# Attention and two gated layers on one core: raw weights loaded one by one, the first block's roots taken together, normed rows moved to the first down phase, three products placed among the last attention pieces

## The chip, the core and the metric

The kernel runs on one core of one Trainium2 chip. The metric is the device time of one execution in microseconds, as a median of several runs. The engines are TensorE (PE), VectorE (DVE), ScalarE (ACT), GpSimd (POOL) and SyncE (SP), which here only issues transfers.

## The reference

All arrays are float32: q, k, v of shape (4, 8, 576, 64), s of shape (4, 8, 576), and for each of two layers w_gate and w_val (512, 1536) and w_out (1536, 512).

```python
scores = scale * q @ k.T                    # per batch and head, 32 heads
cum    = cumsum(maximum(s, 0))
bias   = -(cum[:, None] - cum[None, :])
scores = where(causal, -1e9, scores + minimum(bias, 0))
attn   = softmax(scores) @ v                # -> x, 2304 tokens x 512
xn     = x / sqrt(mean(x * x) + 1e-6) * rms_g
y      = (silu(xn @ w_gate) * (xn @ w_val)) @ w_out
out    = (silu(y @ w2_gate) * (y @ w2_val)) @ w2_out
```

## The kernel before

**Attention.** The 32 heads go in 16 pairs, each pair in five query tiles, so 80 units. One list, `order`, is written out by hand, and every engine walks through it and executes its share of each entry, in that order. In the list `S` is the scores of a unit on PE (DVE evicts them with the bias and a row minimum, line 880), `M` the causal mask on POOL, `E` the exponential on ACT, `N` the division on POOL, `T` a transpose of the probabilities on PE with an ACT copy, `PV1` and `PV0` the products with v, `SQ` the sum of squares of x on POOL, `Q` the transposes of q and k. SP issues, at a pair p's second score unit, the next pair's `cum_tail` (one buffer) and `cum_bc` (two buffers), which carry the bias. `LW` loads raw weights: at entry 30, in the first pair, it loads four blocks at once, eight transfers of 256 KB.

**Norm.** For one of the three blocks of tokens `t` and a half `h` of 384 tokens, `R2` (or `R`) sums the squares on PE with a matrix of ones and takes the root on ACT, `RV2` (or `RV`) takes the reciprocal on DVE in four parts of 96 columns, and `XN` multiplies four row tiles per half on DVE (line 908). Before, the roots of block 0 and 1 stand in the attention at three places, those of block 2 in the first step phase, and the 16 `XN` of blocks 1 and 2 also there. A root on ACT between exponentials or tanh costs a table load each way.

**Layers.** Three blocks times two layers give six phases. A phase first has a step phase of 12 iterations with seven products each (`P1` to `P7`, six matmuls per product, a Strassen-like scheme in a split of float32 into a high and a low part), then a down phase with 288 matmuls over 10 of the 12 hidden tiles (`D`, `d`) and the rest in `DL`. Operands are split by `XW` (blocks of x: ACT high, DVE low at line 827, DVE differences at line 842), `WA`, `WS`, `WB` (weights: POOL sums, ACT high, DVE line 955 and POOL line 790 low). In an iteration DVE executes, in a row, lines 977, 955 (twice), 1007, 967, 987, then the norm pieces if any, then 992, 997, 1000. In the down phase DVE line 819 and POOL line 718 make the low parts that each PE piece waits for.

**Banks.** `a_ring`, `b_bank`, `c_ring` name the PSUM banks of the products; banks 4, 5, 0, 1 hold the scores during the attention, banks 6, 7, 2, 3 the ring of transposes.

## Time and profile before

| what | value |
| --- | --- |
| median of 3 runs | 1102.88 us (1102.82 to 1103.8) |
| the profiled execution | 1104.51 us, its span 1102.7 us |
| mean granted TensorE clock | 0.986 |
| busy PE, DVE, ACT, POOL | 95%, 71%, 56%, 66% of the span |
| DMA | 81 GB/s over the span |
| instructions | 19046 |

The span runs from the first to the last instruction of the core. Three stretches matter for the change: the attention (from 0 to 252.81 us, where the first product starts), the first step phase (to 355.95 us) and the first down phase. All later phases repeat the same step and down work without the norm.

### The profile page before, as it was taken

The numbers are of one execution on the slowest core, as the hardware profiler recorded it, in microseconds if no ns is written. First come the engines' busy times: TensorE is split into PE (matmuls) and PEld (weight loads), VectorE is DVE, ScalarE is ACT, GpSimd is POOL, SyncE is SP. The second block draws the span as 40 slices with busy tenths as digits, with TensorE's granted clock in tenths as the row PEclk, the third lists the DMA queues.
The fourth block names the chain that finished last, engine by engine and source line by source line (L and its number), as shares of the span: only waits on it lengthen the run. The fifth ranks groups of instructions, "written<-read, shape, count | busy, mean of one in ns | idle before, by whom it ended". The sixth has DMA issues, their size and how long they took to land.

```text
span 1102.7 us, 19046 instructions
## 1 busy us (share of the span) xinstructions
PE 1042.4 (95%) x5884; PEld 924.9 (84%) x5884; DVE 777.8 (71%) x1441; ACT 613.1 (56%) x1322; POOL 723.7 (66%) x830
## 2 busy tenths in 40 slices
PE   7699988879989999999999999999999999999998
PEld 3465655547888999997799999999879999999987
DVE  6567668875899457878578754888857776488752
ACT  4477776864645445555356553565545564365633
POOL 3477757688775927869468783687845868358731
PEclk9899989989999999999999999999999999999999
DMA  7655534301212311232312231122241223212111
GB/s 153 175 141 129 139 106 119 97 13 39 78 58 78 96 39 42 75 92 72 124 40 77 77 96 58 39 77 73 82 134 39 76 63 96 73 39 72 64 58 58
DMA packets 153618, 89.71 MB, mean 81 GB/s; under 512 B 62190, under 2 KB 135918, under 8 KB 153518
## 3 DMA queue, kind: packets, MB, share of 16 engines
q1 hardware_dynamic: 148718, 87.30, 27.7%
q10 hardware_dynamic: 4800, 1.18, 0.6%
q8 instruction: 49, 0.80, 0.3%
q14 instruction: 51, 0.42, 0.1%
HBM read 83.67 MB, written 4.79 MB: 80 GB/s over the span
## 4 chain that ended last, share of the span: by engine, by line
PE 61%; DVE 9%; issue 2%; POOL 1%; ACT 1%; DMA 0%; DVEq 0%; ACTq 0%; POOLq 0%
PE psum L1316 41%; PE psum L1193 20%; DVE b_sp L827 1%; DVE x_t L908 1%; DVE u_sp L819 1%; DVE x_t L842 1%; DVE u_raw L1000 1%; DVE a_sp L955 1%; DVE u_gate_val L987 1%; DVE th L997 1%; DVE u_gate_val L977 1%; DMA out<-u_gate_val 0%; DVE u_raw L1007 0%; DVE gate L967 0%; ACT wo_sp L1023 0%
## 5 line engine op out<-in xcount | busy, mean ns | idle before, releaser
L1316 PE MATMUL psum<-b_sp,a_sp 128*128 128x384 f32 x3024 | 533.5, 335 | 10.7 <-DVE u_gate_val L977 5.9
L1316 PEld LDWEIGHTS psum<-b_sp,a_sp 128*128 128x128 f32 x3024 | 522.8, 188 | 20.5 <-DVE u_gate_val L977 9.6
L718 POOL TENSOR_TENSOR wo_sp<-raw,wo_sp 128x512 fp32r<-128x512 f32 x72 | 108.1, 1508 | 100.4 <-ACT wo_sp L1023 100.4
L819 DVE TENSOR_TENSOR u_sp<-u_raw,u_sp 128x768 fp32r<-128x768 f32 x72 | 107.7, 1496 | 78.0 <-ACT u_sp L1031 77.3
L1193 PE MATMUL psum<-wo_sp,u_sp 128*128 128x512 f32 x648 | 149.0, 390 | 4.1 <-DVE u_sp L819 3.4
L1193 PE MATMUL psum<-u_sp,wo_sp 128*128 128x384 f32 x864 | 150.3, 334 | 0.0
L1193 PEld LDWEIGHTS psum<-u_sp,wo_sp 128*128 128x128 f32 x864 | 149.9, 188 | 0.0
L790 POOL TENSOR_TENSOR a_sp<-s,a_sp 128x512 fp32r<-128x512 f32 x72 | 101.2, 1405 | 70.6 <-ACT a_sp L1119 70.6
L1193 PEld LDWEIGHTS psum<-wo_sp,u_sp 128*128 128x128 f32 x648 | 121.2, 188 | 31.1 <-DVE u_sp L819 4.8
L777 POOL TENSOR_TENSOR s<-raw 128x256 f32<-128x256 f32 x72 | 77.0, 1070 | 81.3 <-DVE a_sp L955 81.3
L1067 ACT ACTIVATE probs<-probs,neg_max 128x576 f32<-128x576 f32 (+2 forms) x144 | 82.9, 579 | 41.2 <-DVE neg_max L880 41.0
L1151 ACT ACTIVATE th<-gate 128x384 f32<-128x384 f32 x72 | 37.8, 525 | 109.4 <-DVE gate L967 109.4
L790 POOL TENSOR_TENSOR a_sp<-raw,a_sp 128x512 fp32r<-128x512 f32 x72 | 98.4, 1367 | 0.0
L1249 PE MATMUL psum<-ident,probs 128*128 128x128 f32 x400 | 74.0, 297 | 25.1 <-issue 14.2
L750 POOL TENSOR_SCALAR probs<-probs,rden 128x576 f32<-128x576 f32 (+2 forms) x144 | 80.2, 568 | 25.1 <-DVE rden L889 24.6
L1249 PEld LDWEIGHTS psum<-ident,probs 128*128 128x128 f32 x400 | 48.1, 149 | 54.2 <-issue 50.4
L1023 ACT ACTIVATE wo_sp<-raw 128x512 fp32r<-128x512 f32 x72 | 45.1, 626 | 74.7 <-PE psum L1193 74.6
L1059 ACT ACTIVATE pt_f<-psum 128x384 f32<-128x384 f32 (+3 forms) x160 | 64.9, 429 | 29.5 <-PE psum L1249 27.7
L955 DVE TENSOR_TENSOR a_sp<-raw,a_sp 128x512 fp32r<-128x512 f32 x72 | 81.0, 1125 | 0.0
L967 DVE TENSOR_TENSOR gate<-psum,p 128x384 f32<-128x384 f32 x72 | 39.9, 555 | 49.3 <-PE psum L1316 48.0
L880 DVE CUSTOM_DVE_ANT_0 probs<-psum,cum_bc 128x512 f32<-128x512 f32 (+3 forms) x128 | 57.5, 486 | 23.5 <-POOL cum_bc L740 17.1
L782 POOL TENSOR_TENSOR s<-raw 128x256 f32<-128x256 f32 x72 | 68.5, 952 | 5.6
(93 smaller groups left out, 1459.8 us busy)
## 6 DMA issues: line engine op xcount, KB each, us to landing
raw<-in_moe_w_gate SPq DMA_DIRECT2D x72, 256.0 KB, 3.0
raw<-in_moe_w_val SPq DMA_DIRECT2D x72, 256.0 KB, 3.4
raw<-in_moe_w_out SPq DMA_DIRECT2D x72, 256.0 KB, 2.9
cum_bc<-cum_scratch SPq DMA_DIRECT2D x16, 512.0 KB, 9.3
out<-u_gate_val SPq DMA_DIRECT2D x18, 256.0 KB, 2.0
cum_tail<-cum_scratch SPq DMA_DIRECT2D x15, 288.0 KB
k_raw<-in_k SPq DMA_DIRECT2D x32, 128.0 KB, 2.9
q_raw<-in_q SPq DMA_DIRECT2D x28, 128.0 KB, 2.7
```

Source lines behind the costliest of these rows:

```text
L718: nc.gpsimd.tensor_tensor(wo_sp[n % WO_RING][:, LO, :], raw_tiles("wo", n), wo_sp[n % WO_RING][:, HI, :].bitcast(FP32), ALU.subtract).then ...
L750: nc.gpsimd.tensor_scalar(x, x, rden[slot][:, hh:hh + 1], 1.0, ALU.mult, ALU.mult).then_inc(norm_done, 1)
L777: nc.gpsimd.tensor_tensor(s3, raw_block(n, "A11"), raw_block(n, "A21"), ALU.subtract).then_inc(s_made, 1)
L782: nc.gpsimd.tensor_tensor(s2_flat, raw_block(n, "A21"), raw_block(n, "A11"), ALU.subtract).then_inc(s_made, 1)
L790: nc.gpsimd.tensor_tensor(a_blocks(n, LO, first, last), src, a_blocks(n, HI, first, last).bitcast(FP32), ALU.subtract).then_inc(wb_lo_done, 1)
L819: nc.vector.tensor_tensor(us[:, LO, :], u_raw(ph, f), us[:, HI, :].bitcast(FP32), ALU.subtract).then_inc(u_lo_done, 1)
L955: nc.vector.tensor_tensor(a_blocks(n, LO, first, last), src, a_blocks(n, HI, first, last).bitcast(FP32), ALU.subtract).then_inc(wa_lo_done, 1)
L1059: nc.scalar.activation(dst, src, ACT.Copy).then_inc(act_taken, 1)
L1067: nc.scalar.activation(x, x, ACT.Exp, bias=neg_max[slot][:, col:col + 1], scale=-1.0, accum_out=den[slot][:, hh:hh + 1]).then_inc(exp_done, 1)
L1193: mm = nc.tensor.matmul(o, lhs, rhs, start=start and (w, x) == PASSES[0], stop=stop and (w, x) == PASSES[-1])
L1249: mm = nc.tensor.transpose(psum[:, bank, x * P:(x + 1) * P], probs[slot][:, o + kb * P:o + kb * P + P], ident[:, :])
L1316: mm = nc.tensor.matmul(psum[:, bank, 0:W], a_sp[n % GV_RING][:, w, A_PLACE[a_name], kt, :], b_sp[:, B_PLACE[b_name], x, kt, :], start=fre ...
```

## The change

The four raw blocks are loaded one after the other, behind the second score units of pairs 4 to 7. The two roots of block 0 stand together in pair 9 (counted from 0), followed by the reciprocals, `XN` of block 0, `XW` and the first weights at every sixth entry, which ends some two and a half pairs before the attention does. Blocks 1 and 2 have all their roots (`R`) in iterations 1 and 2 of the first step phase, their 16 reciprocals one or two per iteration behind it, in a free part of `x_t`, and their 16 `XN` two per piece in the first down phase. `P1`, `P5` and `P2` of iteration 0 move in among the last pair's entries. The buffers `gate1`, `p1`, `th0` lie where q and k lay, and bank roles are exchanged (4, 0, 6 and 1, 7), so that these three products meet banks of the scores, not of the ring.

```diff
@@ step_order
-            scale = [("R", last, h, 0) for h in range(2)] + [("RV", last, h, c) for h in range(2) for c in range(RV_PARTS)]
-            scale += [("XN", t, h, c) for t in (1, last) for h, c in HALF_ROWS]
...
+            if ph == 0 and j in (1, 2):
+                for h in range(2):
+                    yield "R", j, h, 0
...
-            if ph == 0 and j:
-                yield from scale[3 * j - 3:3 * j]
+            if ph == 0 and j > 1:
+                for n in range(4 * RV_PARTS * (j - 2) // (FT - 2), 4 * RV_PARTS * (j - 1) // (FT - 2)):
+                    yield "RV", 1 + n // (2 * RV_PARTS), n // RV_PARTS % 2, n % RV_PARTS
@@ phase_order
+        scale = normed_rows(1) + normed_rows(2) if ph == 0 else []
...
+            yield from scale[2 * f:2 * f + 2]
@@ order
-    order.insert(30, ("LW", 0, 0, 0))
+    for n in range(RAW_RING):
+        order.insert(order.index(("S", LW_PAIR + n, FULL - 1, 0)) + 1, ("LW", n, 0, 0))
...
-    among(BATCH_PAIRS - 1, 16, 8, scaled((0, 0)))
-    among(2 * BATCH_PAIRS - 1, 16, 8, scaled((0, 1), (1, 0)) + normed_rows(0))
-    among(3 * BATCH_PAIRS - 1, 16, 7, scaled((1, 1)) + first)
+    first = [("RV2", 0, h, c) for h in range(2) for c in range(RV_PARTS)] + normed_rows(0)
+    first += [("XW", 0, n, 0) for n in range(8)] + [(x, 0, n, 0) for x, n in (("WA", 0), ("WS", 0), ("WB", 0), ("WA", 1), ("WS", 1))]
+    among(2 * BATCH_PAIRS - 1, 16, 1, [("R2", 0, h, 0) for h in range(2)])
+    among(2 * BATCH_PAIRS - 1, 22, NORM_APART, first)
+    AHEAD = (("P1", 12), ("P5", 8), ("P2", 5))
+    for x, behind in AHEAD:
+        mlp.remove((x, 0, 0, 0))
+        order.insert(len(order) - behind, (x, 0, 0, 0))
@@ SP
-                    for k in range(RAW_RING):
-                        load_raw(k)
+                    load_raw(a)
@@ banks
-    a_ring, b_bank, c_ring, spare = (4, 6, 0), 5, (7, 1), (2, 3)
+    a_ring, b_bank, c_ring, spare = (4, 0, 6), 5, (1, 7), (2, 3)
```

The end of the attention on PE, where line 1249 is a transpose, 1257 `PV0`, 1267 `PV1` and 1316 a product (before):

```order
L1231 MATMUL psum<-k_f,q_f 128x128 x2
L1257 MATMUL psum<-pt_f,v_f 64x256 x2
L1257 MATMUL psum<-pt_f,v_f 64x128 x2
L1249 MATMUL psum<-ident,probs 128x128 x18
L1267 MATMUL psum<-pt_f,v_f 64x320 x6
L1267 MATMUL psum<-pt_f,v_f 64x192 x2
L1267 MATMUL psum<-pt_f,v_f 64x64 x2
L1249 MATMUL psum<-ident,probs 128x128 x2
L1257 MATMUL psum<-pt_f,v_f 64x256 x2
L1257 MATMUL psum<-pt_f,v_f 64x128 x2
L1316 MATMUL psum<-b_sp,a_sp 128x384 x102
L1278 MATMUL psum<-sq_sum,ones 128x384 x2
```

The same place in the changed kernel, with transposes at line 1262, `PV0` at 1270, `PV1` at 1280, products at 1332 and the sums for the roots at 1294:

```order
L1262 MATMUL psum<-ident,probs 128x128 x8
L1332 MATMUL psum<-b_sp,a_sp 128x384 x6
L1262 MATMUL psum<-ident,probs 128x128 x3
L1332 MATMUL psum<-b_sp,a_sp 128x384 x6
L1262 MATMUL psum<-ident,probs 128x128 x7
L1332 MATMUL psum<-b_sp,a_sp 128x384 x6
L1280 MATMUL psum<-pt_f,v_f 64x320 x6
...
L1332 MATMUL psum<-b_sp,a_sp 128x384 x54
L1294 MATMUL psum<-sq_sum,ones 128x384 x2
L1332 MATMUL psum<-b_sp,a_sp 128x384 x42
L1294 MATMUL psum<-sq_sum,ones 128x384 x2
```

Three products of six matmuls stand between the last transposes, and there are two pairs of sums in the step phase where there was one.

One iteration of the first step phase on DVE (before), from line 1007, the eviction of `P4`, to line 977:

```order
L1007 SCALAR_TENSOR_TENSOR u_raw<-psum,th 128x384
L967 TENSOR_TENSOR gate<-psum,p 128x384
L987 TENSOR_TENSOR u_gate_val<-psum,u_gate_val 128x384
L908 SCALAR_TENSOR_TENSOR x_t<-x_t,g_col,sq_sum 128x384 x3
L992 SCALAR_TENSOR_TENSOR th<-th,gate 128x384
L997 SCALAR_TENSOR_TENSOR th<-th,u_gate_val 128x384
L1000 SCALAR_TENSOR_TENSOR u_raw<-u_gate_val,th 128x384
L977 TENSOR_TENSOR u_gate_val<-psum,u 128x384
```

An iteration there on DVE in the changed kernel:

```order
L1021 SCALAR_TENSOR_TENSOR u_raw<-psum,th 128x384
L981 TENSOR_TENSOR gate<-psum,p 128x384
L1001 TENSOR_TENSOR u_gate_val<-psum,u_0 128x384
L917 RECIPROCAL x_t<-x_t 128x96 x2
L1006 SCALAR_TENSOR_TENSOR th<-th,gate 128x384
L1011 SCALAR_TENSOR_TENSOR th<-th,u_gate_val 128x384
```

Three multiplications have become two short reciprocals, or one.

The start of the first down phase on DVE in the changed kernel, with the low part of the hidden tiles at line 835, the weights' at 971 and `XN` at 924:

```order
L835 TENSOR_TENSOR u_sp_2<-u_raw,u_sp_2 128x768
L971 TENSOR_TENSOR a_sp<-raw,a_sp 128x512
L924 SCALAR_TENSOR_TENSOR x_t<-x_t,g_col 128x384 x2
L835 TENSOR_TENSOR u_sp_0<-u_raw,u_sp_0 128x768
L971 TENSOR_TENSOR a_sp<-s,a_sp 128x256
L924 SCALAR_TENSOR_TENSOR x_t<-x_t,g_col 128x384 x2
L835 TENSOR_TENSOR u_sp_1<-u_raw,u_sp_1 128x768
```

Behind each low part that PE waits for, two multiplications have come to stand.

## Rows read from the trace of the kernel before

**Rows 1.** Page, part 2: granted TensorE clock in 40 slices, in tenths

```profile
PEclk9899989989999999999999999999999999999999
```

**Rows 2.** Windows: start:end, length, busy PE, PEld, DVE, ACT, POOL, clock, DMA

```profile
227.97:252.81 24.84, 17.62 (x101) 11.07 (x100) 14.01 (x39) 13.63 (x39) 22.09 (x31) 0.79 0.00 0
252.81:355.95 103.14, 93.78 (x511) 87.53 (x509) 87.62 (x130) 52.94 (x110) 74.01 (x70) 1.00 0.21 62
355.95:406.06 50.11, 50.11 (x290) 50.11 (x290) 23.71 (x22) 21.35 (x33) 33.32 (x26) 1.00 0.28 84
...
546.66:634.57 87.91, 87.91 (x506) 87.21 (x505) 66.22 (x103) 50.47 (x104) 59.43 (x58) 1.00 0.22 67
```

**Rows 3.** Timeline of pair 1's end: start, duration, engine, line [idle before, releaser]

```profile
35.05 0.54 SPq L631 DMA_DIRECT2D cum_tail<-cum_scratch  x1
...
44.65 0.32 POOL L730 TENSOR_TENSOR cum_tail<-cum_tail,mask_t 128x64 f32<-128x64 f32 x1 [10.60 <-DMA cum_tail<-cum_scratch]
```

**Rows 4.** Timeline of DVE: a mark per pair, the eviction of its first scores

```profile
25.02 0.52 DVE L880 CUSTOM_DVE_ANT_0 probs<-psum,cum_tail,neg_max 128x288 f32<-128x288 f32 x1 [0.19 <-DVE neg_max L880]
45.84 0.52 DVE L880 CUSTOM_DVE_ANT_0 probs<-psum,cum_tail,neg_max 128x288 f32<-128x288 f32 x1 [0.19 <-DVE neg_max L880]
...
83.47 0.52 DVE L880 CUSTOM_DVE_ANT_0 probs<-psum,cum_tail,neg_max 128x288 f32<-128x288 f32 x1 [0.19 <-DVE neg_max L880]
...
98.72 0.52 DVE L880 CUSTOM_DVE_ANT_0 probs<-psum,cum_tail,neg_max 128x288 f32<-128x288 f32 x1 [0.19 <-DVE neg_max L880]
...
135.49 0.52 DVE L880 CUSTOM_DVE_ANT_0 probs<-psum,cum_tail,neg_max 128x288 f32<-128x288 f32 x1 [0.19 <-DVE neg_max L880]
...
154.19 0.52 DVE L880 CUSTOM_DVE_ANT_0 probs<-psum,cum_tail,neg_max 128x288 f32<-128x288 f32 x1 [0.19 <-DVE neg_max L880]
...
195.85 0.52 DVE L880 CUSTOM_DVE_ANT_0 probs<-psum,cum_tail,neg_max 128x288 f32<-128x288 f32 x1 [0.19 <-DVE neg_max L880]
...
211.41 0.52 DVE L880 CUSTOM_DVE_ANT_0 probs<-psum,cum_tail,neg_max 128x288 f32<-128x288 f32 x1 [0.19 <-DVE neg_max L880]
...
227.97 0.52 DVE L880 CUSTOM_DVE_ANT_0 probs<-psum,cum_tail,neg_max 128x288 f32<-128x288 f32 x1 [0.19 <-DVE neg_max L880]
```

**Rows 5.** Timeline: the pair of roots in the first step phase, PE and ACT

```profile
273.60 1.45 PE L1278 MATMUL psum<-sq_sum,ones 128*128 128x384 f32 x4
276.00 1.28 ACT L1071 ACT_TABLE_LOAD   x1
277.30 1.05 ACT L1071 ACTIVATE sq_sum<-psum,eps_col 128x384 f32<-128x384 f32 x2
```

**Rows 6.** Timeline: pair 8's mark, and its product PV1 on PE

```profile
122.68 0.52 DVE L880 CUSTOM_DVE_ANT_0 probs<-psum,cum_tail,neg_max 128x288 f32<-128x288 f32 x1 [0.18 <-DVE neg_max L880]
...
137.64 2.27 PE L1267 MATMUL psum<-pt_f,v_f 128*64 128x320 f32 x20
```

**Rows 7.** Timeline of the attention's end: POOL's sums and low parts of weights

```profile
242.14 0.72 POOL L777 TENSOR_TENSOR s<-raw 128x256 f32<-128x256 f32 x1
...
249.83 1.26 POOL L790 TENSOR_TENSOR a_sp<-s,a_sp 128x512 fp32r<-128x512 f32 x1
```

**Rows 8.** Timeline of DVE in the first step phase

```profile
292.50 1.96 DVE L901 RECIPROCAL sq_sum<-sq_sum 128x96 f32<-128x96 f32 x3
299.81 0.54 DVE L1007 SCALAR_TENSOR_TENSOR u_raw<-psum,th 128x384 f32<-128x384 f32 x1
...
309.91 2.94 DVE L908 SCALAR_TENSOR_TENSOR x_t<-x_t,g_col,sq_sum 128x384 f32<-128x384 f32 x3
...
344.01 0.54 DVE L1007 SCALAR_TENSOR_TENSOR u_raw<-psum,th 128x384 f32<-128x384 f32 x1
345.41 1.13 DVE L908 SCALAR_TENSOR_TENSOR x_t<-x_t,g_col,sq_sum 128x384 f32<-128x384 f32 x2
```

**Rows 9.** Timeline of DVE in the second step phase, an iteration's two waits

```profile
437.86 0.56 DVE L967 TENSOR_TENSOR gate<-psum,p 128x384 f32<-128x384 f32 x1 [0.42 <-PE psum L1316]
438.90 0.56 DVE L987 TENSOR_TENSOR u_gate_val<-psum,u_gate_val 128x384 f32<-128x384 f32 x1 [0.48 <-PE psum L1316]
```

More of the change, by code:

```diff
@@ L201, in among @@
             at += apart
-    def scaled(*rows):
-        return [("R2", t, h, 0) for t, h in rows] + [("RV2", t, h, c) for t, h in rows for c in range(RV_PARTS)]
-    def normed_rows(t):
-        return [("XN", t, h, c) for h, c in HALF_ROWS]
-    among(BATCH_PAIRS - 1, 16, 8, scaled((0, 0)))
-    first = [("XW", 0, n, 0) for n in range(8)] + [(x, 0, n, 0) for x, n in (("WA", 0), ("WS", 0), ("WB", 0), ("WA", 1), ("WS", 1))]
-    among(2 * BATCH_PAIRS - 1, 16, 8, scaled((0, 1), (1, 0)) + normed_rows(0))
-    among(3 * BATCH_PAIRS - 1, 16, 7, scaled((1, 1)) + first)
-    for t in range(len(BLOCK_HALVES)):
-        for m in range(MLPS):
-            order += phase_order(t * MLPS + m)
+    first = [("RV2", 0, h, c) for h in range(2) for c in range(RV_PARTS)] + normed_rows(0)
+    first += [("XW", 0, n, 0) for n in range(8)] + [(x, 0, n, 0) for x, n in (("WA", 0), ("WS", 0), ("WB", 0), ("WA", 1), ("WS", 1))]
+    among(2 * BATCH_PAIRS - 1, 16, 1, [("R2", 0, h, 0) for h in range(2)])
+    among(2 * BATCH_PAIRS - 1, 22, NORM_APART, first)
+    mlp = [x for t in range(len(BLOCK_HALVES)) for m in range(MLPS) for x in phase_order(t * MLPS + m)]
+    for x, behind in AHEAD:
+        mlp.remove((x, 0, 0, 0))
+        order.insert(len(order) - behind, (x, 0, 0, 0))
+    order += mlp
     S_RINGS = ((4, 5), (0, 1))
@@ L351, in attention_moe_program @@
             wo_sp = [sb(two, f"wo_sp{i}", [P, 2, DM], F32R) for i in range(WO_RING)]
-            th = [sb(two, f"th{i}", [P, W]) for i in range(2)]
-            p1 = sb(two, "p1", [P, W])
+            gate1, p1, th0 = (sb(two, x, [P, W]) for x in ("gate1", "p1", "th0"))
+            u2_0 = sb(two, "u2_0", [P, W])
             u2_gate2_val2 = sb(two, "u2_gate2_val2", [P, 3 * W])
-            u2 = [sb(two, "u2_0", [P, W])[:, :], u2_gate2_val2[:, 0:W]]
+            u2 = [u2_0[:, :], u2_gate2_val2[:, 0:W]]
             gate2, val2 = u2_gate2_val2[:, W:2 * W], u2_gate2_val2[:, 2 * W:3 * W]
@@ L359, in attention_moe_program @@
             u3 = sb(two, "u3", [P, W])
-            gate1 = sb(two, "gate1", [P, W])
+            th = [th0, sb(two, "th1", [P, W])]
             u_sp2 = [sb(two, f"u_sp2_{i}", [P, 2, 2 * W], F32R) for i in range(U_RING)]
@@ L1069, in _ @@
                 elif kind == "R":
-                    act.wait_ge(ss_ready, b + 1)
-                    nc.scalar.activation(tok_cols(sq_sum, a, b), psum[:, rms_bank(b), 0:W], ACT.Sqrt, bias=eps_col[:, :],
+                    act.wait_ge(ss_ready, rms_no(a, b))
+                    act.wait_ge(blocks_done, len(SPLITS[0]))
+                    apart(act)
+                    nc.scalar.activation(rms(a, b), psum[:, rms_bank(b), 0:W], ACT.Sqrt, bias=eps_col[:, :],
                                          scale=1.0 / DM).then_inc(rms_done, 1)
```

30 lines of the change are left out of this document (17 added, 13 removed).

## The prediction, made before the changed kernel was run

> **What bounds the kernel now.** I read the windows first, stage by stage. In an ordinary step phase PE is busy 87.91 of 87.91 us, and in the first down phase 50.11 of 50.11 us: PE bounds both, and what other engines gain there is worth nothing [rows 2]. The first step phase has the same 84 products as the ordinary one and takes 103.14 us, 15.23 more, with DVE busy 87.62 us of it instead of 66.22 [rows 2]. So the removable time lies ahead of 355.95 us, and everything behind it stays. Then I read the attention by a mark per pair [rows 4]. Six steps without any norm work (45.84 to 83.47 and 98.72 to 135.49) take 74.40 us, 12.40 each. Pair 1 to 2 takes 20.82. The last mark lies 24.84 us ahead of the first product, a stretch in which POOL is busy 22.09 us and PE only 17.62 [rows 2]. Last come the clock's slices, which fall to 0.8 behind pair 1's stall, near 150 us and in the last stretch [rows 1].
>
> **A, the raw loads.** At 35.05 us the transfer of `cum_tail` is issued behind eight raw transfers of 256 KB. POOL waits 10.60 us for it, and DVE and PE behind POOL [rows 3]. It is the only stall of this size, and the step is 20.82 - 12.40 = 8.42 us too long, which holds the half-clock time that follows it too. In the changed order each block of two transfers stands behind the `cum_tail` and `cum_bc` of its pair, and what it can hold up are the loads of q, k and v two pairs ahead. The same bytes in quarters, if each still delayed the next `cum_tail` in proportion, would cost 10.60 / 4 = 2.65 us four times, which is the other bound. I take the full 8.4 us, since `cum_tail` is ahead of them in the queue.
>
> **B, the roots in the attention.** The steps with roots are 15.25 (one), 18.70 (two, apart) and 15.56 us (one) [rows 4], so 2.85 + 6.30 + 3.16 = 12.31 us over the plain 12.40, with reciprocals in them. A visit costs ACT two table loads of 1.28 us around the roots, and two roots together take 1.05 [rows 5]: 3.61 us for the new double visit, against some 3.1 for a single one (half of the 1.05). It should cost between a single visit's 2.85 and the two visits' 6.30; it is nearest to the single one, and I take 3.4. Gain 8.9 (6.0 to 9.5).
>
> **C, what is pulled into the attention.** The step from 211.41 to 227.97 holds seven of the eleven DVE operations of `XW` and is 4.16 us too long [rows 4]. All eleven inside the pairs cost 4.16 x 11 / 7 = 6.5, so 2.4 more. The weights bring to POOL eight sums of 0.72 and two low parts of 1.26 us [rows 7], 8.3 us, within three quarters of a pair. Zero if POOL's idle time takes them, 8.3 if POOL bounds there; no row is near to either, and I take about half, 4.0. `XN` of block 0 costs the same as before. Loss 6.4 (2.4 to 10.7).
>
> **D, the attention's end.** Without `XW` and weights the end is short of what it is now: in pair 8 the mark at 122.68 is followed by the end of `PV1` at 139.91, 17.2 us later [rows 6], with a next pair's work interleaved that the last pair lacks. `PV0`, an estimate of 0.9 us by its eight matmuls against `PV1`'s twenty in 2.27, makes 18.1. The three products are 3 x 1.05 = 3.1 us of PE (87.91 / 84 = 1.05 each). PE is idle there for 24.84 - 17.62 = 7.2 us now [rows 2], so part of them fits in. But PE takes them in order, and the last exponential on ACT stands behind the copy of `P1`, so they aren't free. I take 19.5 for 24.84: gain 5.3 (3.5 to 6.7).
>
> **E, the first step phase.** 81 products are left, 81 x 1.05 = 84.8 us. DVE: an iteration was 8.84 us (299.81 to 344.01, five of them), with three `XN` of 0.98, 2.94 us [rows 8]. Without them 5.9 us is left. A reciprocal takes 0.65 [rows 8], so one or two make 6.55 or 7.2, just inside PE's 7.33. In an ordinary iteration DVE waits 0.42 + 0.48 us for PE [rows 9], which covers one reciprocal and not two: 0.4 over. Six iterations have two and four have one: 0 by DVE's sum, 2.4 by these waits, and 5.9 if only one of the two waits can be used (6 x 0.85 + 4 x 0.2). I take 1.9, nearer to the waits' figure than to zero. Roots: the sums of a pair take PE 1.45 us, partly over the ends of its neighbours, and ACT is held for 1.28 + 1.05 and a load back [rows 5]; 1.5 per pair, and now two pairs, 3.0 (1.5 to 5). Start-up: of the present loss of 15.2 us, seven such iterations at 8.84 hold 10.6 and the roots 1.5, which leaves 3.1 for the start, where `P1`'s copy comes behind weight work on ACT; with copy and first weights done earlier I take 1.5 (0 to 3.2). Together 91.2, bounds 86.3 to 98.9: gain 11.9 (4 to 17). Of a former cover nothing is lost here: ACT and POOL are busy 52.94 and 74.01 of 103.14 us [rows 2].
>
> **F, the first down phase.** It receives 16 `XN` of 0.57 us (two in 1.13 [rows 8]), 9 us, on a DVE that is busy 23.71 of 50.11 [rows 2]. Zero by that. The other bound: DVE's multiplications and POOL hold each other up. Three of them took 2.94 us beside POOL's sums, and two took 1.13 where POOL stood still [rows 8], so 0.4 us each goes to waiting. If all of POOL's 33.32 us but an estimated 3 falls in the eight pieces of 50.11 / 12 = 4.18 us that hold `XN`, that is 30.3 + 9.1 = 39.4 us in 33.4: 6.0 behind. Low parts are made about a piece ahead of their use, which absorbs up to 4.2 us, so I take 1.0 (0 to 6).
> The Trainium skill, "SBUF — State Buffer", section "SBUF: two separate sides", speaks against this move: VectorE operations with two SBUF inputs and GpSimd share a port pair under an exclusive lock, and the loser blocks for the whole instruction. The trace agrees: the 2.94 us against 1.13. By the row of DVE alone F would be 0, by the lock 1.8 to 6.0.
> The Trainium skill, "ScalarE: Activation LUTs", section "What ACT_TABLE_LOAD costs", gives 2.66 us for each switch, with a drain behind the 1.28. The trace shows the load at 276.00 and the root at 277.30, no drain [rows 5]. By the page's figure a visit would be 5.3 us, B would gain 13 and E lose 2.6 more; the measurement decides.
>
> **The sum.** -8.4 - 8.9 + 6.4 - 5.3 - 11.9 + 1.0 = -27.1 us. The profiled execution took 1104.51 us with a span of 1102.7, 1.8 us around it; the median of the runs, 1102.88, is 1.6 below that execution. The sum is a difference within the span, so the new span would be 1075.6 and the median 1102.88 - 27.1 = 1075.8 us.
>
> **Rivals.**
> *Crowding.* Pairs 11 to 13 now hold `XW` and all first weights. If POOL bounds there (C at 10.7), the end is 21.3 and PE's clock falls to half again as it does now in the last stretch, 0.79 [rows 2], some 2 us more: 1075.8 + 4.3 + 1.8 + 2 = 1084. For it speaks POOL's 22.09 of 24.84 us in the present end; against it that the pairs have 12.40 us each with no such work.
> *All hidden.* Reciprocals, weights and products fit in idle time: C 2.4, D 6.7, E 86.3, F 0: 1075.8 - 4.0 - 1.4 - 4.9 - 1.0 = 1064.5. For it speaks the slack on each engine; against it that each of these was charged in the steps of before.
> *The loads still stall.* Each quarter holds up a `cum_tail` by 2.65 us: A is worth nothing, 1075.8 + 8.4, about 1084. Against it stands the queue's order.
> *The lock.* `XN` and POOL's weight work exclude each other in the down phase, and PE waits for low parts: F 6 instead of 1, 1080.8. For it the 2.94 us [rows 8]; against it that PE doesn't wait there now at all, although POOL is busy 33.32 of 50.11 us.
> *The products don't go ahead.* `P1` needs all scores evicted, and PE waits in it with transposes behind: the end stays 24.84 and PE's gaps only move: 1075.8 + 5.3 = 1081.
> *Slower.* The clock. In the half-clock slices PE's work takes twice as long. A plain pair holds at most 12.40 us of PE work at full clock [rows 4], so up to 12.4 more at half. If the denser DVE and POOL work from pair 9 on starved PE so far that the clock stays at half, then from 27.1 / 12.4 = 2.2 pairs on the change loses, and four of them give 1075.8 + 49.6 = 1125. Against it: at present the clock is back within a slice or two each time [rows 1], and the pairs keep PE busy.
>
> **How the numbers follow.** The forecast with its own small errors (1070 to 1082, which holds the lock's and the products' rivals too, 0.10 and 0.06 of it) has 0.62; crowding 0.16; all hidden 0.13; loads 0.05; slower 0.02; nothing gained, for a reason that the rows don't show, 0.02, split evenly. The range 1067 to 1087 takes in crowding and the loads with a margin, and leaves out the best part of "all hidden" and the last two, about 0.15 in all. A measurement of this kernel can tell 0.2%, 2.2 us, from no change. Faster by over 0.2%: 0.96; within 0.01; slower 0.03.
>
> **What would show it.** A: no wait for `cum_tail` near 35 us, pair 2's mark near 37.4. B: one table-load visit in the attention, step from pair 9 to 10 near 15.8. C: the last mark near 217.5 instead of 227.97. D: the last `PV0` ends near 237. E: from there 91 us to the first down piece, DVE busy near 77 of it, iterations of 7.3 to 7.6 us. F: the down phase 51 us, with PE waits on line 835 or its POOL counterpart if the lock bites. Everything behind it the same 746.6 us (1102.7 - 356.1). It would be wrong if a new wait in pairs 11 to 13 shows on POOL's weights, or if the iterations stay over 8 us with DVE full.

## The result, and the profile after

The changed kernel takes 1098.05 us in the median of 7 runs (1095.82 to 1100.43) beside 1103.8 for the kernel before (1102.82 to 1104.2): a ratio of 0.9944, with a 95% interval from 0.9932 to 0.9957. It is faster, as forecast, but by 6 us and not by 27. The profiled execution took 1095.82 us with a span of 1094.0, against 1104.51 and 1102.7. The page's clock, to be held against [rows 1]:

```profile
PEclk9999998799999999999999999999999999999999
```

The fall in the second slice is gone, and so is the one near 150 us; the clock now falls for two slices, from 164 to 219 us. The same stretches as in [rows 2], in windows of start:end, length, busy PE, PEld, DVE, ACT, POOL, granted clock, DMA share, GB/s; the first five rows are the attention behind pair 0's mark, then come the end, the step phase, and the down phase up to the second step phase's first long run of products:

```profile
14.43:130.93 116.50, 104.61 (x720) 65.47 (x717) 79.72 (x330) 79.72 (x248) 78.68 (x170) 1.00 0.62 150
130.93:176.42 45.49, 37.31 (x253) 22.89 (x252) 37.66 (x130) 32.13 (x90) 30.74 (x60) 1.00 0.47 121
176.42:198.13 21.71, 15.62 (x81) 10.19 (x83) 19.26 (x47) 12.59 (x33) 16.75 (x23) 0.69 0.31 80
198.13:219.44 21.31, 14.75 (x85) 9.29 (x83) 12.03 (x40) 11.75 (x35) 18.91 (x32) 0.76 0.26 78
219.44:231.00 11.56, 11.56 (x85) 7.47 (x83) 8.76 (x37) 8.91 (x29) 7.57 (x17) 1.00 0.31 97
231.00:248.99 17.99, 16.51 (x122) 11.03 (x118) 7.58 (x34) 11.24 (x35) 11.84 (x23) 1.00 0.01 2
248.99:345.18 96.19, 90.82 (x495) 85.89 (x495) 80.93 (x117) 54.91 (x111) 69.94 (x66) 0.99 0.23 66
345.18:404.11 58.93, 57.84 (x325) 56.89 (x325) 50.19 (x47) 25.60 (x41) 34.84 (x26) 0.98 0.21 64
```

Pairs 12 and 13 take 21.71 and 21.31 us where a plain pair takes 11.56 to 12.4. DVE is busy 19.26 us of the first and POOL 18.91 of the second. The end, 24.84 before, is 17.99; the step phase, 103.14 before, is 96.19.

The marks of pairs 1 and 2 and of pairs 6 to 9, from DVE's timeline (start, duration, engine, line, operation [idle before, releaser]), answer to [rows 4]:

```profile
25.14 0.52 DVE L896 CUSTOM_DVE_ANT_0 probs<-psum,cum_tail,neg_max 128x288 f32<-128x288 f32 x1 [0.19 <-DVE neg_max L896]
38.86 0.52 DVE L896 CUSTOM_DVE_ANT_0 probs<-psum,cum_tail,neg_max 128x288 f32<-128x288 f32 x1 [0.19 <-DVE neg_max L896]
...
88.47 0.52 DVE L896 CUSTOM_DVE_ANT_0 probs<-psum,cum_tail,neg_max 128x288 f32<-128x288 f32 x1 [0.19 <-DVE neg_max L896]
102.68 0.52 DVE L896 CUSTOM_DVE_ANT_0 probs<-psum,cum_tail,neg_max 128x288 f32<-128x288 f32 x1 [0.19 <-DVE neg_max L896]
116.61 0.52 DVE L896 CUSTOM_DVE_ANT_0 probs<-psum,cum_tail,neg_max 128x288 f32<-128x288 f32 x1 [0.19 <-DVE neg_max L896]
130.93 0.52 DVE L896 CUSTOM_DVE_ANT_0 probs<-psum,cum_tail,neg_max 128x288 f32<-128x288 f32 x1 [0.19 <-DVE neg_max L896]
```

Pair 1 to 2 is 13.72 us (20.82 before), but 6 to 9 is 42.46 (36.77 before, three plain steps). Set against each other, in us of span, after minus before:

| stretch (pairs by their marks) | difference |
| --- | --- |
| 1 to 2: stall gone | -7.1 |
| 2 to 5 | -0.9 |
| 5 to 6: one root visit gone | -2.3 |
| 6 to 9: behind the raw loads | +5.7 |
| 9 to 10: two roots together | -2.7 |
| 10 to 15: XN, XW, weights | +10.3 |
| end, last mark to `PV0`'s end | -6.9 |
| first step phase | -7.0 |
| down phase, to the next long run of products | +2.3 |

With +0.1 at the start and -0.3 behind it that is, but for rounding, the 8.7 us between the spans. The two items with the large plus take 16.0 us, where the sum had 0 for the loads and about +3.2 for pairs 10 to 15 (C's 6.4 less the 3.16 of a root visit that goes, which B counts). In the prediction's terms C is then 10.3 + 3.16 = 13.4 us.

### The profile page after: what moved, and what is told of

Read it like the earlier page. It is cut to its first block, busy times and chain, and to the rows that moved or that the text cites. A ratio compares the mean times of both kernels' runs of the same rounds, so it can differ in the third digit from the quotient of the medians.

```text
span 1094.0 us, 19043 instructions
## 1 busy us (share of the span) xinstructions
PE 1038.2 (95%) x5884; PEld 924.2 (84%) x5884; DVE 787.8 (72%) x1441; ACT 606.8 (55%) x1318; POOL 724.0 (66%) x830
## 4 chain that ended last, share of the span: by engine, by line
PE 71%; DVE 13%; issue 5%; POOL 3%; DMA 3%; ACT 2%; SPq 2%; DVEq 0%; POOLq 0%; ACTq 0%
PE psum L1332 45%; PE psum L1206 18%; DMA cum_tail<-cum_scratch 2%; PE psum L1262 2%; DVE u_sp L835 2%; DVE probs L896 2%; DVE b_sp L843 2%; PE psum L1244 2%; DVE a_sp L971 1%; PE psum L1280 1%; DVE x_t L924 1%; DVE x_t L858 1%; PE psum L1248 1%; SPq L635 1%; PE psum L1270 1%
## 5 line engine op out<-in xcount | busy, mean ns | idle before, releaser
L766 POOL TENSOR_SCALAR probs<-probs,rden 128x576 f32<-128x576 f32 (+2 forms) x144 | 82.6, 585 | 14.7 <-DVE rden L905 14.1
L1262 PE MATMUL psum<-ident,probs 128*128 128x128 f32 x400 | 71.3, 292 | 18.3 <-DVE k_f L868 5.9
```

What stands on the lines that cost most here:

```text
L766: nc.gpsimd.tensor_scalar(x, x, rden[slot][:, hh:hh + 1], 1.0, ALU.mult, ALU.mult).then_inc(norm_done, 1)
L1262: mm = nc.tensor.transpose(psum[:, bank, x * P:(x + 1) * P], probs[slot][:, o + kb * P:o + kb * P + P], ident[:, :])
```

## The experiments

Times are medians. The kernel before had 1102.57 to 1104.59 us in the series that they belong to, and all ratios are against it; they compare two series better than the medians do. The kernel with late loads, the second one below, is the base of most others.

**The loads alone**, in the kernel before:

```diff
-    order.insert(30, ("LW", 0, 0, 0))
+    for n in range(4):
+        order.insert(order.index(("S", 4 + n, FULL - 1, 0)) + 1, ("LW", n, 0, 0))
...
-                    for k in range(RAW_RING):
-                        load_raw(k)
+                    load_raw(a)
```

> The kernel before with one part of the change alone: the raw loads one by one behind the second score units of pairs 4 to 7. Theory 1 (SP is held up): in the changed kernel pair 2's mark came 7.0 us earlier (38.86 against 45.84), but the three steps from pair 6 to 9 took 42.46 us instead of 36.77, and there SP issued each cum_tail 3.6 to 3.7 us behind the mark instead of about 1, behind q loads whose issue took up to 4.67 us. If the quarters of raw loads do that by themselves, this kernel shows the same: mark 2 near 39, steps 6 to 9 near 42.5, and a net gain of 7 - 6 = about 1 to 3 us over the kernel before. Rival (the prediction's term A): the loads are free, the slower steps come from something else in the change, and this kernel gains 8 us, with steps 6 to 9 near 36.8.

1100.05 us, 0.998 (0.9968 to 0.9992). Pair 1 to 2 fell from 20.82 to 13.39, 7.4 us; the four steps from pair 5 to 9 became 14.45, 14.81, 14.99 and 14.98 us, and 6 to 9 took 44.78 where it had been 36.77. So the quarters give back what the stall cost, 8.01 / 3 = 2.67 us each over three steps; in the step from 5 to 6 (15.25 before, with a root visit) none shows. The prediction had set aside a bound of 2.65 for each of four.

**The loads late**: `LW_PAIR = 9` in the changed kernel.

> The changed kernel with the same four raw loads behind the second score units of pairs 9 to 12 instead of 4 to 7, where pairs take 13 to 22 us and the DMA engines have a share of 0.31 to 0.45. Theory 1 (SP is held up by the queue in pairs of 12.4 us): steps 5 to 9 fall from 55.4 to about 50 us and the total by 5 to 6 us, to about 1092. Rival: the loads cost the same wherever they stand, or the gain is taken back in the crowded pairs 11 to 13, and the total stays within 2 us of the changed kernel.

1088.78, 0.9871 (0.9854 to 0.9889), 9.3 us under the change as made by the medians, and 8 by the ratios. The steps from pair 6 to 9 are 36.75 us again, and behind pairs 9 to 12, where other work sets the pace, the quarters cost nothing that the marks show. Why the place matters stands in SP's timeline. In the changed kernel, and then with late loads:

```profile
92.19 0.55 SPq L648 DMA_DIRECT2D cum_tail<-cum_scratch  x1
92.78 0.46 SPq L643 DMA_DIRECT2D cum_bc<-cum_scratch  x1
93.29 0.47 SPq L659 DMA_DIRECT2D raw<-in_moe_w_gate  x1
93.80 2.01 SPq L659 DMA_DIRECT2D raw<-in_moe_w_val  x1
95.86 4.67 SPq L635 DMA_DIRECT2D q_raw<-in_q  x2
100.57 2.02 SPq L636 DMA_DIRECT2D q_raw<-in_q  x1
...
106.31 0.53 SPq L648 DMA_DIRECT2D cum_tail<-cum_scratch  x1
```

```profile
94.61 0.92 SPq L635 DMA_DIRECT2D q_raw<-in_q  x2
95.57 1.73 SPq L636 DMA_DIRECT2D q_raw<-in_q  x1
...
101.02 0.53 SPq L648 DMA_DIRECT2D cum_tail<-cum_scratch  x1
```

Behind two raw transfers the two issues of q take 4.67 us instead of 0.92, so SP reaches the next `cum_tail` 3.6 us behind its pair's mark (102.68 to 106.31) instead of 1.9 (99.11 to 101.02). That is 1.7 us, against 1.9 us that each of the three steps from 6 to 9 is too long. And that transfer has no slack. In the chain of waits (start, duration, what), of the changed kernel and then of the one with late loads:

```profile
92.19 9.13 DMA cum_tail<-cum_scratch
```

```profile
101.02 8.86 DMA cum_tail<-cum_scratch
```

From its issue to its use it takes about 9 us of a pair of 12.4 us, and stands in the chain in both. What delays its issue delays the pair.

**The loads issued by ACT**, at the places of the change; `load_raw` issues the same two transfers by `act.dma_start` here:

```diff
@@ SP
-                elif kind == "LW":
-                    load_raw(a)
@@ ACT
+                elif kind == "LW":
+                    load_raw(a)
```

> The changed kernel (loads behind pairs 4 to 7) with the eight raw transfers issued by ScalarE instead of SyncE, at the same entries of the list. Theory 'held issue': the raw transfers hold up SyncE's issues of q (4.67 and 3.92 us for two, against 0.92 with late loads), and through them the issue of cum_tail; issued by another engine they hold up nothing, cum_tail is issued within 1.2 us of the mark, and the steps from pair 6 to 9 come to 12.1 to 12.6 us each, some 5 us less than 42.46, so about 1092 to 1094. Rival 'bytes': what delays cum_tail is that its packets share the transfer engines with 512 KB more; then it lands as late as before, the steps stay 13.9 to 14.3 and the time at 1098.

1092.8, 0.9901 (0.9886 to 0.9917). The time is as the first theory had it, the trace isn't. Pairs 4 to 9 take 67.03 us, against 67.50 with SP's issue and 61.95 with late loads. SP, POOL's wait, and the next issue show why:

```profile
91.40 0.54 SPq L648 DMA_DIRECT2D cum_tail<-cum_scratch  x1
...
97.30 2.77 SPq L636 DMA_DIRECT2D q_raw<-in_q  x1
100.11 2.57 SPq L635 DMA_DIRECT2D k_raw<-in_k  x2
```

```profile
102.82 0.32 POOL L744 TENSOR_TENSOR cum_tail<-cum_tail,mask_t 128x64 f32<-128x64 f32 x1 [4.16 <-DMA cum_tail<-cum_scratch]
```

The tail is issued 1.9 us behind its mark now (89.48), but is used 11.4 us later (91.40 to 102.82) where it had been 9.3 (92.19 to 101.50), and q's and k's issues still drag. With late loads the issue is as late (1.9) and the flight 8.9. So in these pairs the cost has moved from the issue to the flight, and who issues the raw loads changes little. That their bytes take the transfer engines' time is the likely reading; no run sets it apart. The other 4.8 us of the median's gain aren't located: the profiled spans differ by 3.0 only, 0.5 of it in these pairs and most of the rest in small pieces all over the attention.

**The loads late in the kernel before**: the four insertions of the first run, at pairs 9 to 12.

> The kernel before with one thing changed: the four raw blocks are loaded behind the second score units of pairs 9 to 12, one each, instead of all at once in pair 1. Theory 1 (a 12.4 us pair has no room for 512 KB more in the queue, a longer one has): the stall of pair 1 goes, nothing comes in its place, and the total falls by 8 to 11 us, to about 1094. Rival (the price of a quarter, 2.6 us, is paid in any pair): no more than 2 to 3 us are gained, as with loads behind pairs 4 to 7.

1094.42, 0.9923 (0.9899 to 0.9947). This one change of order is worth about as much as the whole change as made, whose interval overlaps it.

**Spacing**: `NORM_APART = 8` instead of 6 in the changed kernel.

> The changed kernel with norm, splits and first weights at every eighth entry instead of every sixth; the same operations. Theory 2 (crowding and the half clock that it brings): steps 11 to 14 take 59.1 us in the changed kernel where 37.2 is plain, with 23.9 us at half clock; spread by a third wider the pieces fall into more idle time, the clock stays up for more of it, and the attention ends 5 to 10 us earlier. Rival (the operations cost what they cost, wherever they stand): the same time moves to pairs 13 to 15, and the attention's end and the total stay within 2 us.

1094.88, 0.9929 (0.9912 to 0.9945), an interval that overlaps the change's. Steps 9 to 15 are flatter, up to 19.70 us, but the last `PV0` ends at 248.85 us, as with six (248.99).

**XW and weights interleaved**, late loads: `WA`, `WS` and `WB` between the `XW` entries.

> The changed kernel with the late loads, and the 13 pieces of XW and first weights mixed (XW, WA, XW, WS, XW, XW, WB and so on) instead of eight XW and then five weight pieces, at the same spacing. In the late-load kernel DVE is busy 19.3 of about 22 us in pair 12, with XW, and POOL 18.9 of 21 us in pair 13, with the weights. Theory 2b (each of the two pairs is bound by one engine with its own pieces): mixed, both pairs share the load, and the attention ends 4 to 8 us earlier. Rival (the pieces hold each other up, DVE against POOL, more when they stand side by side): the attention's end stays or comes later by up to 4 us.

1090.93, 0.9876 (0.9856 to 0.9895). Pairs 12 and 13 took 24.76 and 21.08 us against 22.96 and 20.02, and the last `PV0` ended 3.0 us later.

**Weights spread out**, late loads: their five entries 22 apart.

> The late-load kernel with the five pieces of first weights 22 entries apart, from the end of pair 12 to the start of pair 15, instead of 6; the same operations. Theory 7 (each pair has about 4 us of idle POOL time, which a piece per half pair fits in): the attention ends 4 to 6 us earlier, the total is near 1084. Rival (the pieces cost the same wherever they stand, as when all were 8 entries apart): within 2 us of the late-load kernel's 1088.8.

1088.63, 0.9872 (0.9852 to 0.9893): nothing gained. Steps 11 to 15 became 15.10, 21.43, 17.28 and 15.04, and the end 21.3 us instead of 18.

**XW's work cut**, late loads: DVE's eleven operations in block 0 touch one column each.

> The late-load kernel with the eleven DVE operations of the first XW (differences and low parts of block 0) cut to one column each, and the low parts filled with zeros at the very start instead: block 0's operands are wrong, ACT's high parts and all waits stay. For the steps of pairs 12 and 13 alone, 42.98 us in the late-load kernel where plain pairs take 11.56 each, 19.9 us more. Theory 6 (added DVE and POOL work lies one behind the other here, since it hardly overlaps): without DVE's share, some 10 us of work, these two steps fall by 8 to 12 us, to 31 to 35. Rival (the in-order queues and ACT's copies bound them, not DVE's time): they fall by under 4 us.

The low parts are filled with zeros at the start instead, and the first mark comes 2.9 us later. 1083.38 us (one run). Pairs 12 and 13: 14.55 and 20.09 instead of 22.96 and 20.02, 8.3 us less, so DVE's part of `XW` is 8.3 us of the 19.9 over plain pairs.

**The weights' work cut**, late loads: POOL's sums and low parts of the first weights touch two columns.

> The late-load kernel with POOL's ten operations for the first weights (eight sums and two low parts) cut to two columns each, their buffers filled with zeros at the very start: the first weights are wrong, all waits and the work of ACT and DVE stay. Theory 6 (added POOL work lies in the way in full): the steps of pairs 12 and 13 fall from 42.98 by 7 to 10 us, mostly in pair 13. Rival (POOL's idle time of about 4 us per plain pair takes it, and DVE's part is the price): they fall by under 4 us.

1085.78 us (one run). Pairs 12 and 13: 20.58 and 17.02, 5.4 us less, near neither the 7 to 10 nor the under 4. DVE's and POOL's parts, each cut alone, add up to 13.7 of 19.9; no run locates the other 6.2. ACT's share, which nothing cut, and waits of one engine on another are left for it. The waits of the changed kernel's pairs 12 and 13 (who waits, for whom: us, times, longest):

```profile
ACT a_sp L1126 <- POOL s L798: 7.0, 2, 4.7
...
DVE a_sp L971 <- ACT a_sp L1126: 3.6, 3, 2.0
ACT probs L1080 <- DVE neg_max L896: 3.6, 2, 2.6
...
ACT b_sp L1057 <- DVE x_t L858: 2.7, 2, 1.7
```

ACT stands 7.0 us in a weight's high part until POOL has its sums, with exponentials behind it in its row; DVE stands 3.6 us in the low part until ACT has the high one, with score evictions behind it. No engine is full in both pairs. The reading that the queues wait on each other's heads rests on these waits; no run takes the waits away and leaves the work.

**More PE work**, late loads: the score products of pairs 12 and 13 doubled.

> The changed kernel with the late loads, and the score matmuls of pairs 12 and 13 executed twice (the second overwrites the first with the same values), some 3.2 us of PE work more per pair at full clock. In the late-load kernel these two steps take 42.98 us with 23.9 us at half clock. Theory 2a (the half clock holds up these pairs): with PE kept busier the clock stays up, the half-clock time falls under 10 us, and the two steps get shorter by 2 to 6 us although PE does more. Rival (POOL and DVE bound these pairs, the half clock only follows): the two steps stay at 43 us or grow by up to 6.4, whatever the clock does.

1089.42, 0.9863 (0.9846 to 0.9881). Half-clock time in the whole execution fell from 28.3 to 11.9 us, and the two pairs took 41.96 us instead of 42.98. The low clock follows the idle PE there and isn't what makes the pairs long.

**XW and weights late**, late loads; `norm0` is `RV2` and `XN` of block 0, and `first` the `XW` and weights alone:

```diff
-    among(2 * BATCH_PAIRS - 1, 22, NORM_APART, first)
+    among(2 * BATCH_PAIRS - 1, 22, NORM_APART, norm0)
+    among(3 * BATCH_PAIRS - 1, 18, 7, first)
-    AHEAD = (("P1", 12), ("P5", 8), ("P2", 5))
+    AHEAD = ()
```

> The changed kernel with late loads (1088.8), with XW of block 0 and the first weights back behind pair 14 as in the kernel before, 18 entries behind its sum of squares and seven apart, and without the three products ahead; reciprocals, roots and XN of block 0 stay in pairs 9 to 12. Theory 'two at once': XW and weights cost 19.9 us in pairs 12 and 13, but 4.2 + 6.8 = 11.0 us in the kernel before, since at the end DVE and POOL have idle time; so some 9 us come back and 1.3 us of the products ahead goes: 1080 to 1083. Rival: the work costs the same wherever it stands, the end becomes 25 to 28 us and the last steps 20: 1088 to 1091.

1086.89, 0.9855 (0.9837 to 0.9873): 1.9 us better by the medians and 2.8 by the profiled spans, with intervals that overlap, instead of 6 to 9. Steps 13 and 14 were 14.73 and 18.89 us and the end 22.86. The last `PV0` came 5.4 us earlier than with late loads alone (236.48 against 241.84), and the step phase, which has its three products back, was 2.6 longer. The work is cheaper at the end, not cheap.

**No products ahead** in the changed kernel: `AHEAD = ()`.

> The changed kernel with P1, P5 and P2 back at the head of the step phase. From the last pair's mark to the end of PV0 the changed kernel takes 17.99 us with the three products in it. Theory 3: PE was idle in a part of this stretch, so without them the stretch takes 16 to 17 us, the step phase 3.1 us of products more and up to 1.5 us of start-up waits, and the total grows by 2 to 3.5 us. Rival: the products delay the last transposes by all of their 3.1 us and nothing is gained by moving them: the total stays within 1 us.

1096.99, 0.9943 (0.9928 to 0.9958), not to be told from the change. The last pair's stretch and the step phase, in the windows' form:

```profile
231.98:248.34 16.36, 14.12 (x104) 8.03 (x100) 7.04 (x33) 10.44 (x33) 11.84 (x23) 1.00 0.01 1
248.34:346.56 98.22, 93.36 (x513) 88.44 (x513) 81.89 (x118) 55.88 (x113) 69.77 (x66) 1.00 0.21 63
```

So the three products make the end 1.6 us longer (17.99) and the step phase 2.0 shorter (96.19), 0.4 us in sum. The other 1.0 of the profiled difference lies ahead of the last pair.

**Reciprocals cut**, late loads: the sixteen of blocks 1 and 2 touch one column.

> The changed kernel with the late loads (behind pairs 9 to 12), and the 16 reciprocals of blocks 1 and 2 cut from 96 columns to one: the roots of these blocks aren't inverted, everything else is as it was. In the late-load kernel the step phase takes 95.6 us from the end of PV0 to the first down piece, with iterations of 8.4 us near its end although each has only one or two reciprocals of 0.65 us. Theory 4 (DVE is full in every iteration because it waits for POOL's work on the same buffers as well as doing its own): without the reciprocals the iterations fall to 7.3 us, the step phase to 88 to 90 us. Rival (another wait, of PE for ACT's copy of P1, sets 8.4): the iterations stay over 8 us.

1082.44, 0.9809 (0.9788 to 0.9829). The step phase falls from 95.58 to 89.24 us, its iterations from 8.4 to 7.16 to 7.33. Sixteen reciprocals, one or two per iteration, cost 6.3 us, not 1.9. Eight, one per iteration, cost 0.6: with them alone the step phase takes 89.88 us in a run below.

**XN cut**, late loads: those of blocks 1 and 2 touch one column.

> The changed kernel with the late loads, and the 16 multiplications XN of blocks 1 and 2 cut from 384 columns to one: these blocks aren't normed, everything else is as it was. In the changed kernel the first down phase takes 52.46 us to its last matmul piece and 58.93 us to the next phase's long run, before 50.11 and 56.58, with DVE busy 44.06 us instead of 23.71. Theory 5 (XN beside POOL's weight sums costs PE waits for the low parts): the down phase returns to 50.1 us and the total falls by 2.3 us. Rival (the 2.3 us come from the two reciprocals in front of it and the half-clock slice at its start): the total falls by under 1 us.

1088.6, 0.9858 (0.9839 to 0.9878). From the down phase's start to the next long run 57.80 us instead of 58.90: sixteen `XN` are worth 1.1 us there, half of the 2.3 that the run expected, and the medians don't tell it from nothing. With the reciprocals cut, the run before, it is 58.50 us.

**The norm of blocks 1 and 2 spread over phases**, late loads:

```diff
...
+            if ph < 2 and 2 < j < 11:
+                yield "RV", 1 + ph, (j - 3) // RV_PARTS, (j - 3) % RV_PARTS
+            if ph == 2 and 0 < j < 9:
+                yield normed_rows(2)[j - 1]
...
-        scale = normed_rows(1) + normed_rows(2) if ph == 0 else []
+        scale = normed_rows(1) if ph == 0 else []
...
-            yield from scale[2 * f:2 * f + 2]
+            yield from scale[f:f + 1]
```

The place of block 2's roots in `x_t` is overwritten at the start of the second phase, so block 2 is multiplied by other values here; which instructions run, and their sizes, are as they would be.

> The changed kernel with late loads (1088.8), and the norm of blocks 1 and 2 spread out: in the first step phase only block 1's eight reciprocals, one per iteration from 3 to 10; block 2's eight in the second step phase likewise; XN of block 1 one per piece in the first down phase; XN of block 2 one per iteration in the third step phase. Theory 'DVE full': an iteration of the first step phase is as long as DVE's work, so eight reciprocals less give half of the 6.3 us that cutting sixteen gave, 3.2 us, the down phase gives 0.5 to 1, and the idle 0.9 us per iteration of DVE in the later phases takes the moved work at 0 to 0.2 us each: 1084 to 1087. Rival: in the later phases the two waits of 0.42 and 0.48 us can't be used, each moved operation costs what it saved, and the time stays 1088 to 1090.

1089.55, 0.9871 (0.9855 to 0.9886): no gain in sum. The rival is right about the `XN` and wrong about the reciprocals. The step phase fell from 95.58 to 89.88 us and the down phase with what follows from 58.90 to 56.58, together 8.0. DVE in the first step phase, from one `P4` eviction to the next, of the change as made and then of this run:

```profile
314.32 0.54 DVE L1021 SCALAR_TENSOR_TENSOR u_raw<-psum,th 128x384 f32<-128x384 f32 x1
...
315.72 0.74 DVE L917 RECIPROCAL x_t<-x_t 128x96 f32<-128x96 f32 x1
...
319.61 1.78 DVE L971 TENSOR_TENSOR a_sp<-raw,a_sp 128x512 fp32r<-128x512 f32 x1
321.31 1.50 DVE L971 TENSOR_TENSOR a_sp<-s,a_sp 128x256 fp32r<-128x256 f32 x1
322.74 0.55 DVE L1021 SCALAR_TENSOR_TENSOR u_raw<-psum,th 128x384 f32<-128x384 f32 x1
```

```profile
303.41 0.55 DVE L1021 SCALAR_TENSOR_TENSOR u_raw<-psum,th 128x384 f32<-128x384 f32 x1
...
304.81 0.74 DVE L917 RECIPROCAL x_t<-x_t 128x96 f32<-128x96 f32 x1
...
308.70 0.68 DVE L971 TENSOR_TENSOR a_sp<-raw,a_sp 128x512 fp32r<-128x512 f32 x1
309.30 1.51 DVE L971 TENSOR_TENSOR a_sp<-s,a_sp 128x256 fp32r<-128x256 f32 x1
310.74 0.55 DVE L1021 SCALAR_TENSOR_TENSOR u_raw<-psum,th 128x384 f32<-128x384 f32 x1
```

Both iterations hold one reciprocal, and one takes 8.42 us, the other 7.33. In the change as made DVE is behind from the iteration of two reciprocals ahead, so that its low part of 512 columns falls beside POOL's and takes 1.78 us instead of 0.68. POOL's rows there, of the change, and then the same low part in the kernel before:

```profile
319.55 1.29 POOL L806 TENSOR_TENSOR a_sp<-s,a_sp 128x512 fp32r<-128x512 f32 x1 [1.08 <-ACT a_sp L1134]
320.80 1.73 POOL L806 TENSOR_TENSOR a_sp<-raw,a_sp 128x512 fp32r<-128x512 f32 x1
```

```profile
316.15 0.95 DVE L955 TENSOR_TENSOR a_sp<-raw,a_sp 128x512 fp32r<-128x512 f32 x1
```

In the second step phase an iteration with a reciprocal takes 7.3 us, as without one (7.27): the idle 0.9 us of [rows 9] takes it whole. What was lost again lies in the third step phase, whose eight iterations with an `XN` take 8.4 to 9.0 us over 7.27. From the second phase's long run to the third's it is 286.29 us, where the run with XW and weights late has 278.14: 8.15 us, 1.0 per `XN` after what the last iterations catch up. DVE there:

```profile
556.27 0.92 DVE L924 SCALAR_TENSOR_TENSOR x_t<-x_t,g_col 128x384 f32<-128x384 f32 x1
557.11 1.08 DVE L1006 SCALAR_TENSOR_TENSOR th<-th,gate 128x384 f32<-128x384 f32 x1
558.11 1.09 DVE L1011 SCALAR_TENSOR_TENSOR th<-th,u_gate_val 128x384 f32<-128x384 f32 x1
...
560.52 1.39 DVE L971 TENSOR_TENSOR a_sp<-raw,a_sp 128x512 fp32r<-128x512 f32 x1
561.84 1.50 DVE L971 TENSOR_TENSOR a_sp<-s,a_sp 128x256 fp32r<-128x256 f32 x1
```

At their shortest these take 0.61, 0.49, 0.54, 0.68 and 0.41 us in this run.

**Both**: norm spread out, XW and weights late.

> Both edits of the two runs ahead of it together (norm of blocks 1 and 2 spread out, XW and first weights late). If both theories hold, they add up: 1088.8 - 3.5 - 8 = 1077 to 1079, better than either kernel by over 1.5%. If both rivals hold, 1088 to 1091; if only one of the two gives something, 1081 or 1085.

1087.06, 0.9854 (0.984 to 0.9868), block 2's values as in the run before. The spread norm adds nothing to 1086.89 and the time is far from 1077 to 1079; the same eight `XN` stand in the third step phase. A wait of some 3 us early in the attention (pair 3 to 4: 15.67 us), for which no run shows a reason, is in its profile too.

**The version that the runs point to**: as the last, but block 2's `XN` stand in the third down phase, one per piece, and its roots go to memory and back. SP stores them behind iteration 3 of the first step phase and loads them behind iteration 1 of the second:

```diff
+                elif kind == "RD" and a == 0:
+                    sp.wait_ge(rms_done, rms_no(2, 1))
+                    sp.dma_start(rms_dram, x_t[:, 2:4, 0:W]).then_inc(rms_stored, 16)
+                elif kind == "RD":
+                    sp.wait_ge(rms_stored, 16)
+                    sp.wait_ge(u1_done, step2(1, 1))
+                    sp.dma_start(x_t[:, 2:4, 0:W], rms_dram).then_inc(rms_back, 16)
...
+        scale = normed_rows(1 + ph // 2) if ph in (0, 2) else []
```

> The two edits of e16_both, with two differences: block 2's XN stand one per piece in the third phase's down part (in the step part each made an iteration 1.1 to 1.6 us longer), and block 2's roots are stored to memory behind iteration 3 of the first step phase and loaded back in the second one, since the place that held them in e14_norm_spread and e16_both is overwritten in between. Theory: a reciprocal in an iteration of the second step phase is free (7.3 us with it and without), and an XN in a down phase costs under 0.3 us; so the 5.7 us that the first step phase gained and some 2 us of the first down phase stay, the third phase loses under 2, and e15_first_late's 1086.9 becomes 1079 to 1082. Rival: SyncE's wait for the roots and the two transfers hold up the raw loads behind them, or XN in the third down phase costs as much as before, and it stays at 1085 to 1088.

1078.68 us (1078.3 to 1080.03), a ratio of 0.9777 (0.9763 to 0.9792), 19 us under the change as made. Its windows: the first step phase, the first down phase up to the next long run, the third and the fifth one likewise:

```profile
237.09:329.82 92.73, 91.10 (x513) 88.97 (x514) 75.23 (x112) 55.85 (x113) 69.97 (x66) 1.00 0.23 68
329.82:386.23 56.41, 56.24 (x325) 55.88 (x324) 43.57 (x37) 25.49 (x41) 35.10 (x26) 1.00 0.25 74
...
608.33:664.77 56.44, 56.27 (x324) 55.88 (x324) 43.76 (x38) 25.50 (x41) 35.13 (x26) 1.00 0.26 75
886.00:942.41 56.41, 56.23 (x324) 55.87 (x324) 31.39 (x30) 25.61 (x41) 32.60 (x26) 1.00 0.26 75
```

Eight `XN` in a down phase cost nothing: the third takes 56.44 us with them and the fifth 56.41 without. The same eight in a step phase cost 8 us in the run with the norm spread over phases. From the second phase's long run to the third's it is 278.54 us, with eight reciprocals and the reload inside.

## Why the prediction was wrong

The direction was right, and the sum of -27.1 us was too large by 18.4 us of span: 7.0 of them from A, 7.0 from C, 4.9 from E, and small ones of both signs.

- **A**, -8.4 forecast, -1.4 measured: the stall went as described (-7.1 in the change, -7.4 alone), but the later steps lost 5.7. The step that failed is the sentence that took the full gain "since `cum_tail` is ahead of them in the queue". The next pair's `cum_tail` is held up, by q's issues that drag behind the raw transfers, or by a longer flight when ACT issues them, and with some 9 us on its way in a pair of 12.4 us it has nothing to give. The rival "The loads still stall", given 0.05, had it that each quarter holds up a `cum_tail`. That its price of 2.65 us meets the 2.67 of the loads alone is partly luck: it was a quarter of a wait that arose in another way, three quarters and not four show it, and in the change they cost 1.9 each.
- **B**, -8.9 forecast: the old visit between pairs 5 and 6 gave 2.3, and the step with both roots is 16.02 us, where 15.8 was forecast. With the 3.16 put down for the visit between pairs 13 and 14, which can't be told from C, it is -8.2. The table loads are 1.28 us around a root pair of 1.05, with no gap but 0.01 between load and root, as in [rows 5]: the 2.66 us per switch of the Trainium skill, "ScalarE: Activation LUTs", section "What ACT_TABLE_LOAD costs", isn't seen here either.
- **C**, +6.4 (2.4 to 10.7) forecast, 13.4 measured. Pairs 12 and 13 are 18.2 us over two of the 12.40 that the prediction counted from, where it had 6.5 for `XW` and 4.0 for the weights. The steps that failed are these two prices: `XW`'s was scaled up from one step in front of the attention's end, and the weights' was "about half" of POOL's busy time, which no row supported. Cutting DVE's part of `XW` gave 8.3 us and cutting POOL's part of the weights 5.4, together 13.7 instead of 10.5. The rest, 6.2 of 19.9 over plain pairs of 11.56, was a term that the sum did not have; the waits above let it be read as each entry standing at the head of three queues in turn, with the pair's own work behind it, but that is argued and not shown. Wider, mixed and spread orders left the sum alone; less work made it smaller, and the attention's end by some 2 us. "Crowding" named the place but priced it at 8 us over the forecast with the end and the clock in it, and the clock only follows.
- **D**, -5.3 forecast: -6.9, 17.99 us for a forecast of 19.5. Without the products the end takes 16.36 us, so the estimate of 18.1 from pair 8 was 1.7 too high. The products add 1.6, as the 1.4 in the forecast had it, and bring 2.0 in the step phase.
- **E**, -11.9 forecast: -7.0. The step that failed is the subtraction "Without them 5.9 us is left". The 2.94 us of three `XN` held waiting for POOL, and that wait went over to other operations: the low part of 512 columns takes 1.35 to 1.78 us in the four iterations of 8.4 to 8.7 us, where it took 0.95 in the five before, and the one of 256 columns 1.50 in all four, where it was 0.41 in two of the five. The term that was mis-sized by it is the reciprocals': 1.9 us in the sum, 6.3 by the run that cuts them, which is nearly the whole miss. The Trainium skill, "SBUF — State Buffer", section "SBUF: two separate sides", has VectorE operations with two SBUF inputs and GpSimd exclude each other for whole instructions; the rows agree, 1.50 us against 0.42 for the same 256 columns, and I had used the rule for the down phase alone, where the sixteen `XN` cost 1.1 us. The two root visits were cheaper than the 3.0 us put down: their iterations take 7.95 and 7.74 us, 1.0 over two of 7.33. The bound of 98.9 held the 96.19.
- **F**, +1.0 (0 to 6) forecast: +2.3, of it 1.1 by `XN` and 0.4 by the reciprocals ahead of it. No run locates the rest; with one `XN` per piece, and one reciprocal per iteration ahead, nothing of it is left (56.58 us, as before).

The measured time lies 11 us beyond the range of 1067 to 1087: the range let one cost at a time be at its bad end, and here A was near its own while C lay beyond it.

## What to carry to other kernels

Before a transfer is moved, look for the transfer on the chain of waits that has no slack, and place the moved one where other work sets the pace; standing ahead in the queue protected only the transfer in front, not the one a pair later. Work put between the pairs of a pipeline can wait, and hold up the pair's own work, in every queue that it passes, so neither an engine's idle share nor half of its busy time prices it; here two kinds of work, forecast at 10.5 us, cost 13.7 as the sum of two cuts and 18.2 in the trace. Where two engines exclude each other, taking an operation away frees its own time but not the wait in it. Move such operations to a stretch in which their engine has much idle time, and not merely to one that PE fills: PE fills the later step phases too, and there an `XN` cost 1.0 us.
